# Batch 0: second unit's scans a visit sooner without fillers, low parts of weights and one flip moved, passes with high parts in front

### What is the reference?

```python
# 1: attention with a decaying state, 8 heads of 48
state = alpha[:, :, t, :, None] * state + einsum('bhd,bhe->bhde', k[:, :, t], v[:, :, t])
y[:, :, t] = einsum('bhd,bhde->bhe', q[:, :, t], state)
# 2: two Fourier transforms, real part, norm, channel MLP
mixed = real(fft(fft(x, axis=1), axis=2))
u = x + mixed
un = (u - mean(u)) / sqrt(var(u) + 1e-6)
x = u + relu(un @ w_ch1) @ w_ch2                    # 384 -> 1536 -> 384
# 3: token MLP and channel MLP
h = relu(x.T @ w_tok1) @ w_tok2
u = x + h.T
out = u + relu(u @ w2_ch1) @ w2_ch2
```

### What does the change do?

All of it is in batch 0. In the visits, the second and third piece of scans and those of the second unit move one visit to the front on VectorE and GpSimd, and the fillers of visits 0 to 4 are gone. In the tail, the third flip, its copy and its edge row go behind the Fourier sums; `f1` and the first U sum take first the passes that need only high parts (or parts that are ready), and the first MLP product does too (`first_in`). GpSimd takes the low parts of weights 1 and 2 behind its V terms instead of before; weight 0's moves from a visit to the end of the visits. On VectorE one fold, one low part, the first scans of batch 1 and the last U terms change places. The fillers of the tail go from 10 and 4 to 6 and 1.

```diff
--- before.py
+++ after.py
@@ -42,11 +42,10 @@
                 (7, 0), (7, 1), (6, 0), (6, 1), (9, 0), (9, 1), (10, 0), (10, 1), (8, 0), (8, 1), (11, 0), (11, 1))
 PAUSES = ((0, 1, 2, 3, 4), (0, 1, 11, 15, 21), (0, 1, 11, 15, 21))
 WARM = 4
-FILL = {44: 10, 46: 4}
+FILL = {44: 6, 46: 1}
 TABLES_AT = 11
 HI_AT = (21, 22, 23)
 HI_FOLD, HI_V, HI_MLP = 4, 8, {2: 8, 4: 9, 8: 10, 10: 11}
-LOW_AT = 22
 LOW_MLP = {6: 5, 7: 6, 8: 7, 10: 8, 11: 9, 14: 10, 17: 11}
 EARLY_AT = {18: (0, 1), 19: (2, 3), 20: (4, 5)}
 RANGE_AT = {6: (2, 0, None), 7: (2, 1, None)}
@@ -54,13 +53,13 @@
 RANGED = {2: 2, 3: 6}
 TESTS = len(RANGE_AT)
 TEST_AT = 21
-FILL_TO, FILL_COL = 5, 384
 VISITS = [dict(zip([h for h in range(31) if h not in pauses], range(-2, STEPS))) for pauses in PAUSES] + [{}]
 SUMS_AT = 31
 F1_AT = 33
 V_AT = {40: 0, 41: 1, 43: 2}
 U_AT = {40: 0, 42: 1, 44: 2}
 V_AT_LAST = 41
+LAST_FLIP_AT = 44
 NEXT_AT = 45
 MIDDLE_AT = 41
 NORM_AT = {45: (0, 1), 46: (2,)}
@@ -265,7 +264,7 @@
     s_suf, s_inv, s_pre, s_qk, s_qz, s_krt, s_sc, s_at, s_st, s_vis, s_x = map(
         sem, ["suffix_done", "inverse_ready", "prefix_done", "qk_ready", "qz_ready", "krt_ready", "scores_done",
               "at_ready", "state_ready", "visit_done", "x_ready"])
-    s_diff = sem("difference_ready")
+    s_diff, s_last_row = sem("difference_ready"), sem("last_row_ready")
     s_dec = [sem(f"state_decayed{h}") for h in range(2)]
 
     s_ext, s_bad, s_badp, s_flag, s_rl, s_rc, s_rd, s_ry, s_rx = map(
@@ -457,7 +456,7 @@
 
     def flipped(a, j):
 
-        return bank[(5 if a else 2) + j][:, 0:DM]
+        return bank[5 + j if a else (2, 3, 6)[j]][:, 0:DM]
 
     def x2_loaded(b, half):
 
@@ -722,16 +721,15 @@
                 if k == -2:
                     prep_k(0, 1, 2)
                     prep_q(0, 1, 2)
+                    prep_k(0, 3, 1)
                 elif k == -1:
-                    prep_k(0, 3, 1)
+                    prep_q(0, 3, 1)
                 elif k == 0:
-                    prep_q(0, 3, 1)
                     prep_k(0, 4, 2)
                 elif k == 1:
                     prep_q(0, 4, 2)
+                    prep_k(0, NC, 3)
                 elif k == 2:
-                    prep_k(0, NC, 3)
-                elif k == 3:
                     prep_q(0, NC, 3)
                 elif k % 3 == 1 and 3 < k < STEPS - 5:
                     prep_k(0, k + 5, 3)
@@ -749,6 +747,8 @@
             def fourier_v_last(a):
 
                 pool.wait_ge(s_vc, a * 3 + 3)
+                if a == 0:
+                    pool.wait_ge(s_last_row, 1)
                 pool.wait_ge(*un_ready(a, 2))
                 for t in (4, 5):
                     for dst, src, w, op in v_terms(a, t):
@@ -761,16 +761,16 @@
                 if TABLES_AT <= k < TABLES_AT + 4:
                     table, source = tables[k - TABLES_AT]
                     pool.dma_start(table[:], source.bitcast(F32R)).then_inc(s_table, 16)
-                elif k == LOW_AT:
-                    weight_lo(0)
             pool.wait_ge(s_xlo, 2 * KT)
-            for p in (1, 2):
-                weight_lo(p)
+            weight_lo(0)
             for a in range(B):
                 if a:
                     for k in range(-2, STEPS):
                         visit(a, k)
                 fourier_v(a)
+                if a == 0:
+                    for p in (1, 2):
+                        weight_lo(p)
                 fourier_v_last(a)
                 if a + 1 < B:
                     prep_k(a + 1, 0, 1)
@@ -841,7 +841,7 @@
 
                 act.wait_ge(s_bad, 3 * a)
                 act.wait_ge(s_uv, 4 * a)
-                for i in range(2):
+                for i in range(1 if a == 1 else 2):
                     range_of(a, 0, i)
 
             def out_of_range(k):
@@ -874,14 +874,21 @@
             def copy_flipped(a):
                 if a >= 2:
                     act.wait_ge(s_mid, MID_PRIMED + 32 * (a - 1))
-                for j in range(3):
+                for j in range(3 if a else 2):
                     act.wait_ge(s_flip, a * 3 + j + 1)
                     act.activation(us[a % 2][:, 2 * j + 1, :], flipped(a, j), ACT.Copy).then_inc(s_flipc, 1)
 
-            def first_edge_rows():
-
+            def first_edge_row():
+
+                act.wait_ge(s_flipc, 2)
+                act.activation(us[0][0:1, 3, :], x[0:1, 5, :], ACT.Copy).then_inc(s_rows, 1)
+
+            def last_flipped():
+
+                act.wait_ge(s_flip, 3)
+                act.activation(us[0][:, 5, :], flipped(0, 2), ACT.Copy).then_inc(s_flipc, 1)
                 act.wait_ge(s_flipc, 3)
-                act.activation(us[0][0:1, 3:6:2, :], x[0:1, 5:3:-1, :], ACT.Copy).then_inc(s_rows, 1)
+                act.activation(us[0][0:1, 5, :], x[0:1, 4, :], ACT.Copy).then_inc(s_last_row, 1)
 
             def split_x(a, step):
                 for i in ((0, 1), (2,), (3, 4, 5))[step]:
@@ -893,7 +900,7 @@
                     if a == 0 and i == 2:
                         copy_flipped(0)
                     if a == 0 and i == 3:
-                        first_edge_rows()
+                        first_edge_row()
 
             def split_g(a, i):
                 act.wait_ge(s_gp, a * (2 * KT) + i + 1)
@@ -940,10 +947,14 @@
                 if 0 <= h - F1_AT < 2 * KT:
                     split_g(a, h - F1_AT)
                 if h == STD_AT:
+                    if a == 0:
+                        copy_v(0, 2)
                     std(a, 0)
+                    if a == 0:
+                        last_flipped()
                 if h == STD_AT + 1:
                     norm_rows(a, 1)
-                if h in V_AT:
+                if h in V_AT and (a or V_AT[h] < 2):
                     copy_v(a, V_AT[h])
                 for t in NORM_AT.get(h, ()):
                     norm_split(a, t)
@@ -985,6 +996,8 @@
                             weight_hi(2 * (NA + h // 6 - 1) + half)
                     if h % 2 == 0:
                         hidden(b, s)
+                    if b == 0 and h == 0:
+                        range_of(1, 0, 1)
                     if h in VISITS[b]:
                         visit(b + 1, VISITS[b][h])
                     if b == 0 and h in HI_MLP:
@@ -1164,15 +1177,15 @@
                 if k == -2:
                     piece_suffix(1)
                     piece_prefix(1)
+                    piece_suffix(2)
+                elif k == -1:
+                    piece_prefix(2)
                 elif k == 0:
-                    piece_suffix(2)
-                    piece_prefix(2)
                     piece_suffix(3)
                 elif k == 1:
                     piece_prefix(3)
+                    piece_suffix(piece_of(NC))
                 elif k == 2:
-                    piece_suffix(piece_of(NC))
-                elif k == 3:
                     piece_prefix(piece_of(NC))
                 elif k % 3 == 1 and 3 < k < STEPS - 5:
                     piece_suffix(piece_of(k + 5))
@@ -1423,8 +1436,11 @@
                     fold_edges(a, 1)
                 if h == SUMS_AT + 2:
                     fold_low(a, 1)
+                    if a == 0:
+                        fold_high(0, 1)
                     split_x(a, 3)
-                    fold_high(a, 1)
+                    if a:
+                        fold_high(a, 1)
                     split_x(a, 4)
                     split_x(a, 5)
                 if 0 <= h - F1_AT < 2 * KT:
@@ -1455,10 +1471,9 @@
                     norm_split(a, t)
                 if h == NEXT_AT + 1 and a + 1 < B:
                     if a == 0:
-                        prep_suffix(1, 0)
-                        prep_inverse(1, 0)
-                        for p in (3, 4):
-                            weight_lo(p)
+                        weight_lo(3)
+                        for i in range(2):
+                            fourier_u(0, 4, 2, i)
                     else:
                         prep_prefix(a + 1, 0)
                 if h == 46 and a:
@@ -1547,11 +1562,12 @@
                         mlp_sum(b, 0)
                     if h % 2 == 0:
                         hidden(b, s)
-                    if b == 0 and h == 1:
+                    if b == 0 and h == 0:
+                        prep_suffix(1, 0)
+                        prep_inverse(1, 0)
+                        weight_lo(4)
+                    if b == 0 and h == 2:
                         prep_prefix(1, 0)
-                    if b == 0 and h == 2:
-                        fourier_u(0, 4, 2, 0)
-                        fourier_u(0, 4, 2, 1)
                     if b == B - 1 and h == SUMS_OF_W_AT:
                         weight_sums()
                     if b == B - 1 and h == THIRD_AT:
@@ -1799,8 +1815,6 @@
                     pe.wait_ge(s_krt, a * STATES + state_index(was + 2) + 1)
                 if was >= 0:
                     pe.wait_ge(s_x, a * STEPS + was + 1)
-                if a == 0 and 0 <= k < FILL_TO:
```

(62 more changed lines are left out.)

### Where does the old version spend its time?

The page is one execution under the profiler, slowest core; times in us unless marked ns, Lnnn a source line. Parts: engine busy times, 40 slices in busy tenths (PEclk is TensorE's granted clock), DMA queues, the critical chain, the costliest instruction groups (busy, mean ns, idle before and its releaser), DMA issues.

```text
span 871.2 us, 15304 instructions
## 1 busy us (share of the span) xinstructions
PE 862.7 (99%) x5306; PEld 831.8 (95%) x5306; DVE 545.3 (63%) x1303; ACT 353.3 (41%) x911; POOL 187.8 (22%) x319
## 2 busy tenths in 40 slices
PE   9999999999999999999999999999999999999998
PEld 6889999999999999999999999999999999999997
DVE  7878876467766467675444357555755575557545
ACT  3866764336654246653224343311431143114211
POOL 5734443024332124330105312000200020002000
PEclk9999999999999999999999999999999999999999
DMA  8950220031210412200062121001100110010001
GB/s 238 339 177 21 62 62 28 28 97 44 74 36 28 109 36 70 62 1 28 1 213 69 54 77 71 1 1 55 54 0 0 54 55 0 0 54 0 0 1 54
DMA packets 15692, 51.25 MB, mean 59 GB/s; under 512 B 1568, under 2 KB 7104, under 8 KB 13808
## 3 DMA queue, kind: packets, MB, share of 16 engines
q1 hardware_dynamic: 15056, 47.35, 17.7%
q0 software_dynamic: 576, 3.15, 0.9%
HBM read 41.07 MB, written 9.44 MB: 58 GB/s over the span
## 4 chain that ended last, share of the span: by engine, by line
PE 94%; DVE 3%; ACT 2%; issue 1%; DVEq 0%; POOL 0%; ACTq 0%
PE bank L1733 15%; PE bank L1735 15%; PE bank L1734 15%; PE pair L1733 11%; PE pair L1734 10%; PE pair L1735 10%; PE pair L1751 4%; PE bank L1772 3%; PE bank L1781 2%; PE pair L1762 2%; PE bank L1777 1%; PE pair L1747 1%; PE bank L1740 1%; PE bank L1881 1%; ACT hh L1038 1%
## 5 line engine op out<-in xcount | busy, mean ns | idle before, releaser
L1038 ACT ACTIVATE hh<-tiles 128x384 fp32r<-128x384 f32 x96 | 50.4, 525 | 195.4 <-DVE tiles L1640 195.3
L1470 DVE SCALAR_TENSOR_TENSOR hl<-bank,hh 128x384 fp32r<-128x384 f32 x96 | 53.3, 555 | 111.3 <-ACT hh L956 111.2
L1733 PE MATMUL bank<-nh,w1h 128*128 128x384 f32 x288 | 101.7, 353 | 0.0
L1733 PE MATMUL pair<-w2h,hh 128*128 128x384 f32 x288 | 101.1, 351 | 0.5 <-DVE u L1353 0.5
L1735 PE MATMUL bank<-nh,w1l 128*128 128x384 f32 x288 | 96.9, 336 | 0.0
L1734 PE MATMUL pair<-w2l,hh 128*128 128x384 f32 x288 | 96.8, 336 | 0.0
L1735 PE MATMUL pair<-w2h,hl 128*128 128x384 f32 x288 | 96.8, 336 | 0.0
L1734 PE MATMUL bank<-nl,w1h 128*128 128x384 f32 x288 | 96.8, 336 | 0.0
L956 ACT ACTIVATE hh<-bank 128x384 fp32r<-128x384 f32 x96 | 46.9, 488 | 101.4 <-PE bank L1735 100.9
L785 POOL TENSOR_TENSOR u<-u,x2l 128x384 f32<-128x384 f32 x20 | 20.9, 1066 | 269.1 <-DVE u L1676 269.0
L1645 DVE SCALAR_TENSOR_TENSOR hl<-tiles,hh 128x384 fp32r<-128x384 f32 x96 | 53.4, 556 | 27.7 <-ACT hh L1038 26.4
(11 more groups left out here) (258 smaller groups left out, 2281.1 us busy)
## 6 DMA issues: line engine op xcount, KB each, us to landing
qkap<-qka SPq DMA_DIRECT2D x14, 1011.5 KB, 7.4
raw_a<-w_ch SPq DMA_DIRECT2D x6, 768.0 KB, 13.2
mid<-u SPq DMA_DIRECT2D x8, 576.0 KB, 2.8
raw_b<-w_ch SPq DMA_DIRECT2D x6, 768.0 KB, 6.1
vt<-v SPq DMA_DIRECT2D x15, 288.0 KB, 7.6
xr<-mid SPq DMA_DIRECT2D x7, 576.0 KB, 4.1
out<-u SPq DMA_DIRECT2D x7, 576.0 KB, 2.8
raw_t<-w_tok SPq DMA_DIRECT2D x2, 768.0 KB, 5.7
```

Source lines behind the costliest of these rows:

```text
L1038: act.activation(hh[:, i % 4, :], tiles[:, i % 4, :], ACT.Relu).then_inc(s_hhi, 1)
L1470: dve.scalar_tensor_tensor(out=hl[:, s % 4, :], in0=bank[s % 2][:, 0:HALF], scalar=0.0, in1=hh[:, s % 4, :].bitcast(F32), op0=ALU.max, op1 ...
L1733: pe.matmul(out_ap, wh, rh, start=first, stop=False)
```

### How fast was the old version?

| what | before |
|---|---|
| time, median of 3 runs | 873.58 us (873.23 to 887.51) |
| time of the profiled execution | 873.0 us |
| its span | 871.2 us |
| PE (TensorE) busy | 862.7 us, 99% |
| DVE (VectorE) busy | 545.3 us, 63% |
| ACT (ScalarE) busy | 353.3 us, 41% |
| POOL (GpSimd) busy | 187.8 us, 22% |
| chain that ended last, by engine | PE 94%, DVE 3%, ACT 2%, issue 1% |
| granted TensorE clock | 9 tenths or more of full speed in all 40 slices |

### Faster or slower?

Run time stayed within half a per cent, down by 0.2%.

| | before | changed |
|---|---|---|
| time, median of 20 runs | 873.12 us (872.40 to 887.82) | 878.13 us (870.16 to 890.76) |
| ratio to before | | 0.998, 95% interval 0.9971 to 0.9989 |
| profiled execution | 873.0 us, span 871.2 | 870.88 us, span 869.1 |

The ratio compares undisturbed executions; it leaves out 10 of 20 executions of the changed kernel (884 to 891 us) and 4 of 20 of the kernel before (near 887 us), in which TensorE had the low clock for a long stretch, and these alone make the changed median the larger one. So the ratio gives about 1.7 us, within the range forecast (868.3 to 872.6) but about half of the 3.3 us of the sum.

What follows compares the result with a forecast made beforehand. TensorE, 99% busy, bounds the kernel; only batch 0's first 74 us are latency-bound. Gains 0.8 + 0.9 + 0.3 + 0.9 + 0.5 = 3.4 us, less 0.1 for new waits: 873.6 - 3.3 = 870.3 us, range 868.3 to 872.6.

Steps and rivals of the forecast that it cites:

- visits: Batch 0's visits: five steps take about 7.5 us instead of 9.09; half of the excess counted, 0.8 us gained.
- third flip behind, high parts first: Batch 0's tail: third flip leaves the path before the transform, 0.7 us; starting on high parts, about 0.2; together 0.9.
- norm beside GpSimd: Tail: low parts of weights on GpSimd beside the norm, part of 0.1 us taken off for new small waits.
- fillers that ended late: Tail: fillers of 0.43 us each during the wait for the norm, some ending later than needed; 0.3 us gained.
- first MLP product: First MLP pass started at 68.34 though the last high part was there at 67.44; 0.9 us gained.
- last U terms: First output product waited about 0.5 us for the last U terms, which now come earlier; 0.5 us gained.
- new small waits: Tail: third flip and low parts of weights on GpSimd beside the norm, together costing 0.1 us.
- The rival: Norm in the tail, a follow-up's forecast: ScalarE's new order makes it late, so moving subtractions frees no instruction; no chance given.
- excess of 1.6 us: First five visit steps, 9.09 us against about 7.5: fillers and a 0.44 us wait for GpSimd's product.
- The way to the slow side: Before the norm's transposes: TensorE idles, clock falls to 1.2 GHz, first MLP products slow; costs 5 us, ending at 875.3.

### Why was the prediction nearly right in time, and where its sum was not?

The forecast was 3.3 us less, 870.3 us, range 868.3 to 872.6. Measured: ratio 0.998 (0.9971 to 0.9989), about 1.7 us less; the profiled execution 870.88 against 873.0 us. "At full clock" below means executions whose mean granted clock was at least 0.999 of full speed; there it is 870.6 against 873.0 us, 2.4 less. (The forecast of 870.3 started from 873.6, the median of three executions, which is 0.6 too high; the number that compares is the 3.3.) The direction and the range held, because batch 0's visits and tail are bound by waits between engines and what is gained there reaches the end: the spans of the two profiled executions differ by 2.1 us.

The main cause that the sum did not arrive is that the change put two GpSimd subtractions of weights beside the norm, where they hold up two tiny VectorE instructions: 0.78 and 1.27 us instead of 0.17 and 0.16, a loss of 1.7 us at that place. With one of the two subtractions moved in front, the second instruction took 0.16 us and the first still ended with the subtraction that was left; with both moved away, the two took 0.17 us or less again.

What this is worth at the end of the kernel is less well known. On a kernel with ScalarE's range tests also spread over later visits, moving the subtractions took the time at full clock from 870.0 to 869.5 us only, since VectorE's wait for the last V terms then held the first hidden tile; with that order and one of ScalarE's changed as well it was 868.55 us.

Term by term, from one profiled execution of each kernel (the measured terms add up to 2.3, the spans differ by 2.1). The visits' row depends on when a load landed, which differed by up to 1.9 us between profiles.

| term | forecast | measured | how read |
|---|---|---|---|
| visits | -0.8 us | -0.6 us | first sum of the fold starts at 45.35 instead of 45.94 |
| first fold | none | -0.5 | that sum takes 0.46 instead of 0.99 us |
| third flip behind, high parts first | -0.9 | -1.0 | VectorE's first difference is 2.12 us ahead, flips 1.12 |
| norm beside GpSimd | at most +0.1 | +1.7 | norm's rows 0.40 ahead instead of 2.12 |
| fillers that ended late | -0.3 | -0.4 | norm's transposes 0.76 ahead |
| first MLP product | -0.9 | -0.7 | first pass 1.50 ahead |
| last U terms | -0.5 | -0.8 | first visit inside the MLP at 74.91 instead of 77.24 |

- The step that failed is the 0.1 us "for new small waits (third flip, low parts of weights on GpSimd beside the norm)". The place was named, the price was off by 17 times. I had priced them as work on an idle engine. But VectorE and GpSimd can hinder each other: the instructions held up were a TENSOR_SCALAR with source and target in SBUF and a TENSOR_TENSOR with both inputs in SBUF, and each ended within 0.03 us of the end of a GpSimd instruction. Between them a RECIPROCAL (0.18), and beside them sums with one input in PSUM, kept their times. The rival, that the norm was late because ScalarE got the last flip's copy in front of its row, fell: that order stayed while both instructions were free. The Trainium skill, on the page SBUF — State Buffer, section Who interferes with whom, has a VectorE instruction with two SBUF inputs contend with a GpSimd instruction that reads SBUF, and one in a 2-port mode contend with GpSimd, as an exclusive lock in which whoever issues first blocks the other for its whole length. The trace agrees for the TENSOR_TENSOR; the TENSOR_SCALAR waited in the same way, but no row says in which mode it ran.
- The same mechanism probably gave the 0.5 us that nobody had forecast: weight 0's subtraction had stood beside the first sum of the fold, both of whose inputs lie in SBUF, and no longer does. With it alone put back, executions at full clock took 871.05 us instead of 870.6; no profile shows the sum's duration there.
- The visits: the prediction counted half of an excess of 1.6 us and came close to the end value (0.6) by luck. The visits got all of it (1.58 us ahead at the sixth step; about 1.0 by the fillers and 0.5 by the scans, since visit 10 starts at 23.32 us before, at 21.80 in the changed kernel and at 22.82 with the fillers put back), and then lost 0.9 at the load of unit 3, issued at 8.82 and landed at 25.17 us. With the range tests spread over later visits the flips started 0.97 us sooner, and executions at full clock took 870.0 instead of 870.6 us; there the next load, of weights, held ScalarE. With the visits' fillers put back nothing was lost at full clock (870.55).
- The first product on high parts was right in kind and size: without it 870.9 us instead of 870.0, 0.9 us.
- The way to the slow side, a fall of the clock in the tail's wait for the norm, did not happen with 6 and 1 fillers, but it is real: without any, PE was idle for 4.86 us, the granted clock stood at 0.50 for about 6 us behind it, and the kernel took 873.3 instead of 870.7 us, 2.6 more where the prediction had 5. That the visits would bring a fall was not foreseen at all: the visits' part alone lost the clock (a mean granted clock of 0.983 or less) in 3 of 4 executions and the changed kernel in 10 of 20, which cost 13 us and more, against 5 of 80 of the kernel before. In the seven kernels with ScalarE's range tests at later visits, which then meet the load of unit 3 later, it was 1 of 50. Shorter falls make up the difference between the 2.4 us at full clock and the 1.7 of the ratio: five more of the changed kernel's executions had a mean granted clock of 0.998 and took 871.45 to 872.46 us, against 870.16 to 870.88 at 1.0. Where their clock fell was not seen, as none of them was profiled.

### What carries over to other kernels?

An instruction moved to an idle GpSimd is not free if VectorE then does small work with SBUF inputs: look at what VectorE reads in that stretch, and put GpSimd's long instructions beside VectorE instructions that read PSUM (shown here for sums of 128x193). When a chain of waits is shortened, look for the loads that it will run into next, since an engine that comes earlier to a load gains nothing and TensorE's idle time there can cost the clock for what follows. The change, the range tests spread, the low parts moved away from the norm and two orders of queue (last U terms behind the first split, two high parts later), together, took the kernel from 873.0 to 868.55 us.

### What did the runs show of the hardware that was not expected?

- A small instruction can pay for a long one: a TENSOR_TENSOR on three elements per partition took 1.27 us instead of 0.16, ending 0.02 us after a GpSimd subtraction of 1.81 us. The other way round, GpSimd's V terms behind the norm took 1.71 us for two instead of 1.00 while VectorE subtracted two SBUF operands (0.95 us, at 64.70).
- A short idle time of TensorE can be dear. In the profiled execution with the visits' part alone, TensorE waited 1.83 us for a load; the granted clock then was 0.51 from 29 to 60 us, though PE counted as busy for all 31 of them, and the execution took 885.6 us, 13.9 more than the one at full clock. Three more profiles that show such a fall have PE's wait behind a load just before it: 1.82 and 1.66 us at unit 3's, and 1.37 at unit 2's. With ScalarE's range tests spread over later visits, PE's wait at unit 3's load was gone and none of six executions did this. But the wait for unit 2's load stays (up to 0.80 us in the profiles of kernels with the tests spread), and with one low part moved as well one execution of six still lost the clock, so spreading the tests made the fall rare and did not rule it out. The Trainium skill, on TensorE: Matmul & The Clock Gate, section What's actually happening, has 1.2 GHz as the level after idle time; the trace shows the same level, 0.50, but what kept the clock there through 31 busy us was not tried.
- Loads varied enough to matter: the load of unit 3 let ScalarE start at 25.19 us in the changed kernel's profile and at 26.41 in that of the visits' part alone; the latest profile has 27.11.
